# Another order for the small engines' work and the loads in the first batch's body of an attention and gated-MLP kernel

**Profile.** The page is one execution under the profiler, slowest core; times in us unless marked ns, Lnnn a source line. Parts: engine busy times, 40 slices in busy tenths (PEclk is TensorE's granted clock), DMA queues, the critical chain, the costliest instruction groups (busy, mean ns, idle before and its releaser), DMA issues.

```text
span 948.1 us, 14686 instructions
## 1 busy us (share of the span) xinstructions
PE 923.3 (97%) x5980; PEld 863.1 (91%) x5980; DVE 601.9 (63%) x943; ACT 375.5 (40%) x564; POOL 362.1 (38%) x230
## 2 busy tenths in 40 slices
PE   6889899999999999999999998999999999999998
PEld 5789799899999998999999997999999989999987
DVE  6566766657746656576356797866667666667660
ACT  3562432534524425345234255533434333434331
POOL 4875644446426444464204133322222222232320
PEclk8899999999999999999999999999999999999999
DMA  8715315135062161330312302020202020200001
GB/s 270 221 62 195 117 38 193 45 88 174 12 177 78 39 192 42 90 126 12 134 55 91 111 13 73 12 84 23 73 23 73 23 73 23 83 23 20 27 23 55
DMA packets 50482, 77.84 MB, mean 82 GB/s; under 512 B 4336, under 2 KB 22768, under 8 KB 49520
## 3 DMA queue, kind: packets, MB, share of 16 engines
q1 hardware_dynamic: 45808, 67.48, 22.4%
q10 hardware_dynamic: 4608, 9.44, 2.6%
HBM read 56.97 MB, written 18.89 MB: 80 GB/s over the span
## 4 chain that ended last, share of the span: by engine, by line
PE 88%; DVE 7%; issue 2%; POOL 2%; ACT 1%; DMA 0%; ACTq 0%; DVEq 0%; POOLq 0%
PE psum L447 51%; PE psum L439 28%; PE psum L505 3%; PE psum L481 2%; PE psum L588 2%; PE psum L540 1%; DVE plain_arena L1318 1%; DVE split_arena L1300 1%; DVE plain_arena L1211 1%; DVE plain_arena L1129 1%; POOL plain_arena L1507 1%; POOL plain_arena L1519 1%; DVE plain_arena L1242 0%; DVE split_arena L1460 0%; DVE plain_arena L1316 0%
## 5 line engine op out<-in xcount | busy, mean ns | idle before, releaser
L447 PE MATMUL psum<-split_arena 128*128 128x288 f32 x4032 | 559.2, 297 | 4.6 <-DVE split_arena L1197 2.3
L447 PEld LDWEIGHTS psum<-split_arena 128*128 128x128 f32 x4032 | 545.7, 189 | 11.8 <-DVE split_arena L1197 3.4
L439 PE MATMUL psum<-split_arena 128*128 128x512 f32 x1248 | 296.7, 391 | 3.5 <-DVE split_arena L1460 2.6
L439 PEld LDWEIGHTS psum<-split_arena 128*128 128x128 f32 x1248 | 230.5, 188 | 50.7 <-DVE split_arena L1460 3.5
L1609 POOL TENSOR_TENSOR plain_arena<-plain_arena 128x576 f32<-128x576 f32 x64 | 107.4, 1679 | 281.6 <-ACT plain_arena L910 281.6
L1321 DVE SCALAR_TENSOR_TENSOR plain_arena<-plain_arena 128x576 f32<-128x576 f32 x64 | 96.2, 1503 | 2.2
L1316 DVE TENSOR_SCALAR plain_arena<-plain_arena 128x576 f32<-128x576 f32 x64 | 36.0, 563 | 90.2 <-ACT plain_arena L904 90.2
L1553 POOL TENSOR_TENSOR plain_arena<-plain_arena 128x576 f32<-128x576 f32 x32 | 46.5, 1454 | 111.6 <-DVE plain_arena L1255 111.6
L904 ACT ACTIVATE plain_arena<-psum 128x576 f32<-128x576 f32 x64 | 41.6, 650 | 105.3 <-PE psum L447 74.5
L910 ACT ACTIVATE plain_arena<-plain_arena 128x576 f32<-128x576 f32 x64 | 43.7, 683 | 43.5 <-DVE split_arena L1460 40.4
L1460 DVE TENSOR_TENSOR split_arena<-plain_arena,split_arena 128x576 fp32r<-128x576 f32 x64 | 53.2, 832 | 10.9 <-ACT split_arena L916 10.0
(11 more groups left out here) (80 smaller groups left out, 788.9 us busy)
## 6 DMA issues: line engine op xcount, KB each, us to landing
x_dram<-plain_arena ACTq DMA_DIRECT2D x32, 288.0 KB, 2.1
plain_arena<-x_dram SPq DMA_DIRECT2D x8, 1152.0 KB, 5.7
out_rows<-plain_arena SPq DMA_DIRECT2D x36, 256.0 KB, 2.0
plain_arena<-in_v SPq DMA_DIRECT2D x32, 256.0 KB, 3.2
plain_arena<-in_kT SPq DMA_DIRECT2D x7, 1152.0 KB, 8.5
plain_arena<-in_q SPq DMA_DIRECT2D x7, 1024.0 KB, 5.6
plain_arena<-in_k SPq DMA_DIRECT2D x7, 1024.0 KB, 5.6
plain_arena<-in_w_in SPq DMA_DIRECT2D x8, 512.0 KB, 5.4
```

The costliest lines, as they stand in the source:

```text
L439: mm = e.matmul(out, stat[s], mov[m], start=first and n == 0, stop=last and n == 2, skip_group_check=True)
L447: mm = e.matmul(out[:, h, 0:NH], stat[s], mov[m][:, h * NH:(h + 1) * NH], start=first and n == 0, stop=last and n == 2, skip_group_check=True)
```

**Old kernel.**

| | before |
|---|---|
| median of 3 runs | 952.04 us (949.38 to 952.87) |
| profiled execution, its time | 949.92 us |
| profiled execution, its span | 948.1 us |
| mean granted TensorE clock | 0.991 of full speed |
| TensorE matmul busy | 923.3 us, 97% |
| VectorE busy | 601.9 us, 63% |
| ScalarE busy | 375.5 us, 40% |
| GpSimd busy | 362.1 us, 38% |
| HBM traffic | 56.97 MB read, 18.89 MB written |

**Task.**

```python
def _attn_ref(q, k, v):                       # q, k, v: (8, 8, 576, 64)
    q_s = np.exp(q - np.max(q, axis=-1, keepdims=True))
    q_s = q_s / (np.sum(q_s, axis=-1, keepdims=True) + 1e-09)
    k_s = np.exp(k - np.max(k, axis=2, keepdims=True))
    k_s = k_s / (np.sum(k_s, axis=2, keepdims=True) + 1e-09)
    kv = np.einsum('bhsd,bhse->bhde', k_s, v)
    return np.einsum('bhsd,bhde->bhse', q_s, kv)

def _moe_ref(x, w_in, g_ln, w_sg, b_sg, w_out):    # x: (8, 576, 512), w_in: (512, 1024)
    h = gelu_tanh(x @ w_in)
    u, v = (h[..., :d_ff // 2], h[..., d_ff // 2:])
    v_n = (v - mean(v)) / np.sqrt(var(v) + 1e-06) * g_ln
    v_s = np.einsum('ts,bsd->btd', w_sg, v_n) + b_sg[None, :, None]
    return x + (u * v_s) @ w_out

def _moe2_ref(x, w_in, conv_w, w_out):
    h = np.maximum(x @ w_in, 0.0)
    c = conv_along_sequence(h, conv_w)           # 3 taps
    return (h * sigmoid(c)) @ w_out
# the three run one after the other
```

**Patch.** It reorders instructions within the lists of VectorE, ScalarE, GpSimd and the loads, nearly all in `body(0, 1, 2)` and just before it, and adds two waits to the loads' list: batch 2's k is issued after its q has landed, and body 1's first load after the four stores of batch 0's x1 have landed. TensorE's list is the same. The diff:

```diff
--- before.py
+++ after.py
@@ -341,10 +341,10 @@
             load_w(W_SG[2], w_sg_raw[2])
             e.wait_ge(kv_step, NJ - 1)
             load_w(W_SG[0], w_sg_raw[0])
+            load_kT(1)
             load_q(1)
             e.wait_ge(w_lo, 2)
             load_w(W_SG[1], w_sg_raw[1])
-            load_kT(1)
             load_k(1)
             e.dma_start(gcol, g_ln).then_inc(consts_in, 16)
             e.dma_start(conv, conv_w).then_inc(consts_in, 16)
@@ -370,6 +370,9 @@
                     load_v(m + 1, 3)
                     load_kT(n)
                 else:
+                    if isinstance(m, int) and m == 1:
+                        for x in x1_out:
+                            e.wait_ge(x, 32)
                     if n is not None:
                         load_kT(n)
                     load_v(m + 1, 2)
@@ -381,6 +384,8 @@
                     load_v(n, 0)
                     load_v(n, 1)
                     load_q(n)
+                    if isinstance(m, int) and m == 0:
+                        e.wait_ge(q_in, 32 * n)
                     load_k(n)
                     load_v(n, NJ - 1)
                     if isinstance(m, int) and m == 0:
@@ -958,6 +963,7 @@
 
                 hi_x(m, DT - 2)
                 if late:
+                    exp_k(a, 1)
                     exp_k(a, 2)
                     exp_q(a, 2)
                 hi_x(m, DT - 1)
@@ -979,15 +985,15 @@
                     hi_vn(m, 0)
                 for f in range(FT):
                     gelu_u(m, f)
-                    if start and f == 0:
-                        hi_vn(m, 0)
+                    if start and f < 2:
+                        hi_vn(m, f)
+                    if start and f == 1:
+                        hi_vn(m, 2)
                     if f % 2 == 0 and not start:
                         tile(f // 2 + 1)
-                    if start and f >= 2:
-                        hi_late(W_OUT, w_out_raw, w_out_hi, f - 2)
-                    if f == (0 if a is not None else 1):
+                    if not start and f == (0 if a is not None else 1):
                         hi_vn(m, 1)
-                    if f == (1 if a is not None else 2):
+                    if not start and f == (1 if a is not None else 2):
                         hi_vn(m, 2)
                 if a is None:
                     e.wait_ge(u_done, B * FT)
@@ -998,6 +1004,8 @@
                         exp_q(a, u)
                     for u in range(NU):
                         exp_k(a, u)
+                    for w in range(len(W_OUT)):
+                        hi_late(W_OUT, w_out_raw, w_out_hi, w)
                 for f in range(FT):
                     if start:
                         if f == 1:
@@ -1026,18 +1034,14 @@
                     if a is not None and d >= 2:
                         hi_x(a, d - 2)
                         if start:
-                            if d == 2:
-                                exp_q(n, 0)
-                                exp_q(n, 1)
-                            else:
-                                exp_k(n, 0)
+                            exp_q(n, d - 2)
                         elif n is not None:
                             exp_k(n, d - 2)
                     if a is None and d == DT - 1:
                         tile_steps(0, 0, 0)
                     store_x1(m, d)
                 if start:
-                    exp_k(n, 1)
+                    exp_k(n, 0)
                 elif n is not None:
                     exp_k(n, 2)
                     exp_q(n, 2)
@@ -1342,6 +1346,8 @@
                 lo_q(0, 4)
                 lo_x(0, 0)
                 lo_x(0, 1)
+                max_k(1, 0)
+                max_k(1, 1)
 
             def body(m, a, n):
 
@@ -1357,16 +1363,14 @@
                 lo_x(m, DT - 2)
                 if start:
                     max_q(a, 0)
+                    max_q(a, 1)
                 elif late:
                     sum_q(a, 0)
                 elif a is not None:
                     sum_q(a, 1)
                 lo_x(m, DT - 1)
                 if start:
-                    max_q(a, 1)
                     max_q(a, 2)
-                    max_k(a, 0)
-                    max_k(a, 1)
                 elif late:
                     sum_q(a, 1)
                     sum_q(a, 2)
@@ -1423,6 +1427,8 @@
                 if start:
                     max_k(n, 0)
                     max_k(n, 1)
+                    max_q(n, 0)
+                    max_q(n, 1)
                 elif n is not None:
                     max_q(n, 0)
                     max_q(n, 1)
@@ -1431,21 +1437,17 @@
                     lo_w2(5)
                 add_x(m, 0)
                 add_x(m, 1)
-                if start:
-                    max_q(n, 0)
                 add_x(m, 2)
                 if a is not None:
                     lo_x(a, 0)
                 if start:
-                    max_q(n, 1)
+                    max_q(n, 2)
                 if a is None:
                     set_edges()
                     convolve(0, 0)
                 add_x(m, 3)
                 if a is not None:
                     lo_x(a, 1)
-                if start:
-                    max_q(n, 2)
 
             first_attention()
             body(0, 1, 2)
@@ -1563,8 +1565,8 @@
                 lo_w_sg(2)
                 lo_w_sg(0)
                 sub_q(1, 0)
+                sub_q(1, 1)
                 lo_w_sg(1)
-                sub_q(1, 1)
                 sub_q(1, 2)
 
             def body(m, a, n):
@@ -1574,19 +1576,22 @@
                     for u in range(NU):
                         scale_q(a, u)
                 inverse_deviation(m, 0)
+                if start:
+                    sub_k(a, 0)
                 inverse_deviation(m, 1)
                 lo_vn(m, 0)
                 inverse_deviation(m, 2)
                 lo_vn(m, 1)
                 lo_vn(m, 2)
                 if start:
-                    for u in range(NU):
-                        sub_k(a, u)
+                    sub_k(a, 1)
+                    sub_k(a, 2)
+                    scale_q(a, 0)
                 for f in range(FT):
                     gate(m, f)
                     if start and f == 0:
-                        for u in range(NU):
-                            scale_q(a, u)
+                        scale_q(a, 1)
+                        scale_q(a, 2)
                     if start and f < 2:
                         lo_w_out(f)
                 if n is not None:
```

**Estimate beforehand.** TensorE, busy for 97% of the span, was taken to bound the kernel. Gains of 0.9 (u gelu), 3.3 (scaled q) and 2 (seam) sum to 6.2 us; predicted 946.0 us, range 942.8 to 949.6.

**After the run.** The edit hardly moved the run time (-0.2%).

| | before | after |
|---|---|---|
| median, 20 runs each | 949.43 us | 948.08 us |
| ratio after to before, 95% interval | | 0.998 (0.9971 to 0.9989) |
| profiled execution, its time | 949.92 us | 948.56 us |
| profiled execution, its span | 948.1 us | 946.8 us |
| TensorE matmul busy | 923.3 us | 923.9 us |

A small gain, 1.4 us by the medians and 1.9 us by the ratio (0.2% of 949.43).

A forecast was written before the change was run, and what follows sets the result against it.

The forecast's parts named there:

- The kernel is bound by TensorE, and only its gaps and slow stretches can be won: Whole kernel: TensorE is busy for 97% of the span; between about 30 and 120 us its waits total 6.5 us.
- 0.9 us for the u gelu and 3.3 for the scaled q, clock included: Batch 0's second u gelu wait goes whole, 0.9 us; batch 1's scaled q wins 3.3 of 2.6 + 1.4 us.
- At the seam, two q maxima fit into VectorE's free 2.17 us and about 2 us are won: Seam to batch 1: two q maxima move ahead of the first residual add, helping win about 2 of 3.0 us.
- ScalarE rounds the second x piece before the second exponential: Seam to batch 1: this new ScalarE order, with the moved q maxima, should take about 2 of 3.0 us.
- The way to the other side: a late q holds the adds, and a late k exponential holds batch 1's third x rounding, 956.7 us: Seam: exposed 5.6 us k transfer, only the early 0.9 won, about 956.7 us; chance of over 0.5% slower 0.04.

**Why the prediction was partly right and partly wrong.**

The main cause of the small result is that the change is two halves of opposite sign. What it does ahead of the o parts (k maxima into an idle stretch, the u gelu first, the w_out roundings out of the exponentials' way, q scaled ahead of the gate) is worth 3.5 us: with that half alone the kernel took 0.9963 of before (0.995 to 0.9976). What it does from the first o part on costs 2.1 us: alone it took 1.0022 of before (1.0012 to 1.0033). Three things make that cost: VectorE's q maxima hold the first residual add by 2.1 to 2.3 us, a 1 MB load of k holds the store that the third add needs (4.9 us instead of 2.2), and TensorE's granted clock falls behind the two waits. Together 0.998.

The prediction was 946.0 us, with 942.8 to 949.6 as the range; the time was 948.08, within the range, but the gain was 1.4 to 1.9 us and not the 6.2 that it summed, and less than the 0.5% to which it gave 0.64. That the time lies within the range is luck: the forecast counts from the three executions of the kernel before that were known then, 952.04 us, and the median of twenty is 949.43, which lies in the range itself. It is 952.04 less the sum of 6.2 us, 945.8, put at 946.0; the same sum taken off 949.43 would have been 943.2.

- **The kernel is bound by TensorE, and only its gaps and slow stretches can be won.** Right: both traces have 923 to 924 us of matmul time.
- **0.9 us for the u gelu and 3.3 for the scaled q, clock included.** Right, and a little low: from the tail of batch 0's v product to the first o part TensorE took 36.86 us instead of 41.33, 4.47 less, of which 1.52 was the clock, back from a granted 0.96 to 1.00. All but a 0.6 us wait, for the copy of v_n's tail, went.
- **At the seam, two q maxima fit into VectorE's free 2.17 us and about 2 us are won.** This is the step that failed; the seam lost 2.34 us instead, 1.49 in idle time and 0.85 in clock. It has three faults. First, the two maxima don't fit, for they need batch 2's q. In the kernel before VectorE was free from 92.6 to 94.8 us, but the last part of q landed at 93.6, and the two maxima take 2.35 us. After the change it was tighter still: TensorE came to the first o part 3.7 us earlier (82.81 instead of 86.50), VectorE's k maxima started only 1.7 us earlier, the free time was down to 0.2 us, and q landed at 91.0, when the first add's operand was ready; the add started 2.3 us late. It was not the first half's gain alone that closed the gap: with the second half alone the add still started 2.1 us late, and the maxima began when q landed. Second, the load of k after q was priced only for k's own users. What it did was to move 1 MB of loads into the moment in which the x1 stores go out: the store took 4.9 us, the third residual add waited 2.8 us for its buffer, and TensorE 2.9 us for the x split behind it. With k issued at once again the wait was 1.8 us and the kernel took 0.9956 of before (0.9939 to 0.9973); with k issued only after the store had landed, the store took 2.2 us and the profile lists no wait of the add. Third, the two waits of 1.6 and 2.9 us brought the clock down: the twelve products behind them took 4.50 us instead of 2.91.
- **ScalarE rounds the second x piece before the second exponential.** Named as part of that gain, and right in direction: with the q maxima back between the adds and k issued at once, the seam (from the first o part to batch 1's v tail) took 30.80 us with ScalarE's new order and the loads' wait for the x1 stores, and 32.97 without them. The two were not tried apart; in the trace a wait of 1.7 us of TensorE behind that rounding goes.
- **The way to the other side: a late q holds the adds, and a late k exponential holds batch 1's third x rounding, 956.7 us.** The first part of it came true at this change's size: q's landing set the start of the maxima, and they held the adds. The price named for it was another. The second part is real as a mechanism, though not at this size: in the changed kernel GpSimd waited 6.0 us for the broadcast of the k maxima and TensorE did not notice. With the k load put off by a further 5 us TensorE waited 10.1 us for the third x split and the kernel took 956.18 us. What the prediction had not named is the longer part of that chain: k itself landed 5.9 us after its issue, but the 2 KB of k maxima, issued behind it, took 7.6 us to DRAM instead of the 4.8 of before, and their broadcast another 4.8.

With both wrong steps undone, the maxima between the adds again and k issued at once, the kernel took 944.90 us, 0.994 of before (0.9926 to 0.9953), 5.4 us under the 950.33 us that the kernel before took beside it: near the sum of 6.2 us that the prediction made, with another split: 4.47 us ahead of the first o part and 0.82 at the seam (30.80 instead of 31.62), not 4.2 and 2. Undone singly, they took 0.64 and 1.04 us off the seam's stretch; together 3.16. Of the 1.48 us more, 1.0 is busy time (29.20 and 29.45 us singly, 28.22 together), that is the clock, which had a mean of 0.95 in each single case and of 1.00 in the double one; the other 0.5 is idle time.

Three things stay open. With k issued at once VectorE still waits 1.8 us for the store (0.9 with the maxima back too); the broadcast of the k maxima is in flight beside it in the one trace, the last of k and v in the other, but no run took them away. With k issued at once the ratio is 2.3 us lower, of which the seam shows 1.04; that trace also comes to the v tail 1.7 us earlier (44.24 us instead of 45.95), in a part that its edit does not touch. And which of the first half's moves carries how much of the 3.5 us was not tried.

The Trainium skill has a rule for the store, in "DMA: Bandwidth & Descriptors", section "Queues, rings and completion order": each DMA engine takes turns, packet by packet, between the queues that have work, and a transfer's completion lands only after every earlier write of that engine, across its queues. By that rule a store issued by ScalarE shares the engines with a load issued by SyncE, though they sit on different queues; the traces agree, with 2.2 us for the store when the k load is kept away and 4.6 to 6.6 us inside its flow.

**What to carry to other kernels.**

An engine's idle gap is of use only from the moment at which the input of the work lands: look up both, and shift the stretch by what the other edits gain before you count on the gap. Put a large load where no store that somebody waits for goes out, and look for small transfers queued behind it. Time two edits together as well as alone: here the removal of either of two neighbouring waits left the clock down, and the removal of both won more than the sum.

**What the runs showed of the hardware.**

- A store of 288 KB, issued by ScalarE, landed in 2.1 to 2.2 us with little or nothing else moving. It took 4.6, 4.9 and 6.6 us when a load of 1 MB from SyncE had been issued 4.0, 4.0 and 1.8 us ahead of it, 5.9 us beside a load of 1152 KB issued with it, and 3.9 us beside the 256 KB broadcast of the k maxima.
- 2 KB written to DRAM behind 1 MB of k on the same queue took 3.9 to 5.2 us when k had been issued 5.4 to 7.7 us ahead of it, and 6.0 to 7.6 us with 1.6 or 1.7 us between them.
- TensorE's clock fell at the seam when it had waited 1.6 us and, 3.4 us of work later, 2.9 us. Over the stretch from 102.29 to 106.62 the granted clock was 0.61, that is most of it at the lower of the two levels, 1.2 GHz. Waits of 1.6 and 1.9 us with the same work between them (k issued at once), of 1.3 and 2.6 us (the second half alone) and a single one of 4.1 us (the maxima put back) brought it down as well, each with a mean of 0.95 over the seam. Waits of 1.7, 0.5 and 0.4 us did not, nor did 2.0, 1.7 and 0.9 us with 3.8 us or more between them. The Trainium skill, in "TensorE: Matmul & The Clock Gate", section "What's actually happening", says that the throttled state is the default and activity releases it; these stretches agree in that the products right behind the waits are the slow ones.
